# Retention in double steps of two batches, with the first weight's parts loaded and split later

## The edit

Steps now go by pairs of batches: (0, t) and (1, t) stand side by side, then (0, t+1) and (1, t+1), and likewise for batches 2 and 3. TensorE makes both scores, then both older outputs, then both updates. The states of two batches share one PSUM bank and one copy by ScalarE; the outputs of two batches share two banks, and those of the very last step have two others. Scores have four banks instead of three. The parts of w_in are loaded one by one behind the tiles of batches 2 and 3, and the places where ScalarE rounds them and GpSimd makes the remainders are set anew. In the last stage one copy of ScalarE (keep(2, 0)) moves ahead of the rounding of a gate. The number of matmuls and the bytes loaded stay the same. Only changed lines and their neighbours are shown.

```diff
@@ -174,7 +174,7 @@
         vdec = tables[:, P + NT * PAIRS:TABLES].rearrange("p (t c) -> p t c", t=NT)
-        ret = at("ret", c, [2, 2, PAIRS, P]); c += 2 * 2 * PAIRS * P
+        ret = at("ret", c, [4, 2, PAIRS, P]); c += 4 * 2 * PAIRS * P
         ret_tail = at("ret_tail", c, [2, 2, PAIRS, TAIL]); c += 2 * 2 * PAIRS * TAIL
...
@@ -194,8 +194,8 @@
         banks = [psum[:, i * BANK:(i + 1) * BANK] for i in range(8)]
-        ps_scores, ps_update = banks[0:3], banks[3]
-        ps_out0 = [psum[:, (4 + 2 * j) * BANK:(6 + 2 * j) * BANK].rearrange("p (b c) -> p b c", b=2) for j in range(2)]
+        ps_scores, ps_update = banks[0:4], banks[4]
+        ps_out0, ps_last = [psum[:, j * BANK:(j + 2) * BANK].rearrange("p (b c) -> p b c", b=2) for j in (6, 4)]
         ps_h, ps_t, ps_y = [psum[:, j * FF1:(j + 1) * FF1] for j in range(2)], banks[4:6], banks[6:8]
...
@@ -262,11 +262,16 @@
-        WIN_HI_AT, WIN_LO_AT = ((1, 4), (2, 0), (2, 1), (2, 2)), ((2, 2), (2, 3), (3, 0), (3, 2))
+        WIN_HI_AT, WIN_LO_AT = (11, 13, 15, 17), (13, 15, 17, 18)
...
-            return b * NT + t
+            return b // 2 * 2 * NT + 2 * t + b % 2
+        def tile_at(i):
+            g, r = divmod(i, 2 * NT)
+            return 2 * g + r % 2, r // 2
...
@@ -274,7 +279,7 @@
-            return step(b, t) + 1 - (b + t // FULL) // 2
+            return step(b, t) + 1 - b // 2 - (b % 2 if t == FULL else 0)
...
@@ -283,7 +288,7 @@
-            j = b * FULL + t
+            j = b // 2 * 2 * FULL + 2 * t + b % 2
             return j % TILE_SLOTS, j // TILE_SLOTS
...
@@ -308,15 +313,23 @@
-            return ret_tail[:, b % 2, h] if t == FULL else ret[:, step(b, t) % 2, h]
+            return ret_tail[:, b % 2, h] if t == FULL else ret[:, step(b, t) % 4, h]
...
-            return ps_scores[(2 * i + h) % 3]
-        def update(b, t):
-            return b * UPDATES + t
+            return ps_scores[(2 * i + h) % 4]
+        def out_banks(b, t):
+            return ps_last if (b // 2, t) == (BATCH // 2 - 1, NT - 1) else ps_out0
+        def state_of(g, t):
+            return g * UPDATES + t
+        def state_block(b, p, h):
+            return slice(p * P + (h + b) % 2 * HDIM, p * P + ((h + b) % 2 + 1) * HDIM)
...
@@ -360,26 +373,28 @@
             load_kv(0, 0)
-            for b in range(2):
-                for t in range(FULL):
+            for t in range(FULL):
+                for b in range(2):
                     if (b, t) != (0, 0):
...
                         load_kv(b, t)
-                load_qk(b, FULL)
-                load_tail_values(b)
-            for k in range(KM):
-                load_win(k)
-            for dst, src in ((idn, ident), (gln, g_ln)):
-                sp.dma_start(dst[:], src).then_inc(consts_in, 16)
-            for b in range(2, BATCH):
-                for t in range(FULL):
+            load_qk(0, FULL)
+            load_qk(1, FULL)
+            load_tail_values(0)
+            for t in range(FULL):
+                for b in range(2, BATCH):
...
                     load_kv(b, t)
+                load_win(t)
+            load_tail_values(1)
+            for b in range(2, BATCH):
...
                 load_qk(b, FULL)
+            for dst, src in ((idn, ident), (gln, g_ln)):
+                sp.dma_start(dst[:], src).then_inc(consts_in, 16)
             for i in range(K1 // 2):
...
@@ -461,7 +476,7 @@
                     return
-                if b == 0:
+                if b < 2 and t:
                     pool.wait_ge(qdec_made, t)
...
@@ -471,11 +486,10 @@
-            for b in range(BATCH):
-                for t in range(NT):
-                    decayed(b, t)
-                    if (b, t) in WIN_LO_AT:
-                        lo_win(WIN_LO_AT.index((b, t)))
+            for i in range(STEPS):
+                decayed(*tile_at(i))
+                if i in WIN_LO_AT:
+                    lo_win(WIN_LO_AT.index(i))
...
@@ -518,7 +532,7 @@
-            pool.wait_ge(x_ready, NT)
+            pool.wait_ge(x_ready, step(0, 1) + 1)
             hi_x(0)
...
@@ -555,20 +569,20 @@
-            def keep_state(b, t):
-                u = update(b, t)
-                act.wait_ge(update_done, u + 1)
-                if u >= STATES:
-                    act.wait_ge(out_done, step(*divmod(u - STATES, UPDATES)) + 2)
-                act.activation(state[:, u % STATES, :], ps_update, ACT.Copy).then_inc(state_ready, 1)
+            def keep_states(g, t):
+                d = state_of(g, t)
+                act.wait_ge(update_done, 2 * (d + 1))
+                if d >= STATES:
+                    was, of = divmod(d - STATES, UPDATES)
+                    act.wait_ge(out_done, step(2 * was + 1, of + 1) + 1)
+                act.activation(state[:, d % STATES, :], ps_update, ACT.Copy).then_inc(state_ready, 1)
...
                 t0, nq = SEQ_TILES[t]
-                i = step(b, t)
-                act.wait_ge(out_done, i + 1)
+                act.wait_ge(out_done, step(b // 2 * 2 + 1, t) + 1)
                 act.activation(acts[:, :, b * SEQ + t0:b * SEQ + t0 + nq].rearrange("p (c b) q -> p c b q", c=2),
-                               ps_out0[i % 2][:, :, 0:2 * nq].rearrange("p b (c q) -> p c b q", c=2),
+                               out_banks(b, t)[:, :, b % 2 * 2 * P:b % 2 * 2 * P + 2 * nq].rearrange("p b (c q) -> p c b q", c=2),
                                ACT.Copy).then_inc(x_ready, 1)
...
@@ -583,14 +597,21 @@
             act.activation(st(0, VAR), minus_half[:], ACT.Copy)
-            for b in range(BATCH):
+            for g in range(BATCH // 2):
                 for t in range(NT):
-                    if (b, t) != (0, 0):
-                        keep_x(*divmod(step(b, t) - 1, NT))
+                    for b in range(2 * g, 2 * g + 2):
+                        if (g, t) == (0, 0):
+                            break
+                        if (g, t) != (0, 1):
+                            keep_x(*tile_at(step(b, t) - 2))
+                        if step(b, t) in WIN_HI_AT:
+                            hi_win(WIN_HI_AT.index(step(b, t)))
                     if t < UPDATES:
-                        keep_state(b, t)
-                    if (b, t) in WIN_HI_AT:
-                        hi_win(WIN_HI_AT.index((b, t)))
+                        keep_states(g, t)
+                    if (g, t) == (0, 0):
+                        keep_x(0, 0)
+                        keep_x(1, 0)
+            keep_x(BATCH - 2, NT - 1)
             keep_x(BATCH - 1, NT - 1)
...
@@ -730,7 +751,7 @@
                 if i > 1:
-                    for k in range(3):
+                    for k in range(1 if i == 2 else 0, 3):
                         keep(i, k)
...
@@ -738,6 +759,8 @@
                     hi_gate(i, q - 1)
+                if i == 1:
+                    keep(2, 0)
                 hi_gate(i, 3)
@@ -772,9 +795,9 @@
                 causal_of = mask[at_rows, at_rows].unsqueeze(1).to_broadcast([nq, PAIRS, nq])
-                if i >= 2:
-                    dve.wait_ge(out_done, i - 1)
+                if i >= 4:
+                    dve.wait_ge(out_done, i - 3)
                 for h in range(2):
...
@@ -797,15 +820,15 @@
             decayed_values(0, 0)
-            for b in range(BATCH):
-                for t in range(NT):
-                    if (b, t) == (BATCH - 1, NT - 1):
-                        lo_x(0)
-                    mask_scores(b, t)
-                    if step(b, t) + 1 < STEPS:
-                        decayed_values(*divmod(step(b, t) + 1, NT))
-                    if b == 0 and t + 2 < NT:
-                        decay_of(t + 2)
+            for i in range(STEPS):
+                b, t = tile_at(i)
+                if i == STEPS - 1:
+                    lo_x(0)
+                mask_scores(b, t)
+                if i + 1 < STEPS:
+                    decayed_values(*tile_at(i + 1))
+                if b == 0 and t + 2 < NT:
+                    decay_of(t + 2)
             lo_x(1)
...
@@ -953,7 +976,7 @@
             for _ in range(WARM):
-                pe.matmul(ps_out0[1][:, 0, 0:BANK], zeros[:, 0:P], zeros[:], start=True, stop=True)
+                pe.matmul(banks[7], zeros[:, 0:P], zeros[:], start=True, stop=True)
             pe.wait_ge(zeroed, 5)
...
@@ -962,9 +985,10 @@
-            def out_of(i, p, h, nq):
-                return ps_out0[i % 2][rows_of((h + p) % 2), p % 2, p // 2 * nq:(p // 2 + 1) * nq]
+            def out_of(b, t, p, h, nq):
+                at_col = b % 2 * 2 * P + p // 2 * nq
+                return out_banks(b, t)[rows_of((h + p) % 2), p % 2, at_col:at_col + nq]
...
@@ -975,9 +999,9 @@
                     pe.wait_ge(*qk_landed(b, t))
-                if i >= 1:
-                    pe.wait_ge(masked, 2 * i - 1)
+                if i >= 2:
+                    pe.wait_ge(masked, 2 * (i - 1))
                 for p in range(PAIRS):
...
@@ -989,49 +1013,57 @@
             def updates(b, t):
-                u = update(b, t)
```

(62 more changed lines are left out.)

## The computation

```python
scores = scale * np.matmul(q, k.transpose(0, 1, 3, 2))
Dmat = np.where(rel >= 0, gamma[:, None, None] ** rel[None, :, :], 0.0)
x = np.matmul(scores * Dmat, v)                # then tokens x 512
h = x @ w_in                                   # 512 -> 1024
sm = exp(h - max) / (sum + 1e-9)
ln = layernorm(h * sm) * g_ln
x = ln @ w_out                                 # 1024 -> 512
h = x @ w_in2                                  # 512 -> 2048
g = where(h >= 1, h, where(h <= -1, 0, (h + 1) ** 2 / 4))
out = g @ w_out2                               # 2048 -> 512
```

## Baseline

| what | before |
|---|---|
| profiled execution | 662.16 us, its span 660.3 us |
| TensorE busy over the span | 648.1 us (98%) |
| last retention matmul ends, first layer begins | 68.11 us |
| DMA in the retention stage (20 to 30 us) | 406 GB/s |
| TensorE's waits for GpSimd's scaled queries, first 110 us | 2.2 us in 3 waits |
| granted TensorE clock | 1.00 throughout |

### Its profile

One profiled execution on the slowest core, in us unless ns is written; L12 is line 12 of the kernel. 1 busy time (PEld: TensorE's weight loads), 2 busy tenths in 40 slices (PEclk: granted clock), 3 DMA queues, 4 the chain that ended last, 5 costly groups with the idle time before them and its releaser, 6 DMA issues.

```text
span 660.3 us, 10674 instructions
## 1 busy us (share of the span) xinstructions
PE 648.1 (98%) x4092; PEld 568.2 (86%) x4092; DVE 437.3 (66%) x682; ACT 267.9 (41%) x502; POOL 302.7 (46%) x229
## 2 busy tenths in 40 slices
PE   7999999999989999999999999999999999999998
PEld 5888888888878888998999999989999999999996
DVE  5679785184174177037777777777777767777777
ACT  1353566266166256134334433443343333333331
POOL 3468157547377226315544544356445432222232
PEclk9999999999999999999999999999999999999999
DMA  8997404662784607053454444644444558545412
GB/s 326 404 406 266 129 0 167 248 255 108 292 283 145 287 1 287 0 176 138 171 200 191 178 175 176 247 199 176 175 180 182 201 186 314 205 200 199 183 65 95
DMA packets 31009, 129.03 MB, mean 195 GB/s; under 512 B 2800, under 2 KB 12272, under 8 KB 22768
## 3 DMA queue, kind: packets, MB, share of 16 engines
q1 hardware_dynamic: 30528, 128.01, 50.4%
q10 hardware_dynamic: 432, 0.36, 0.2%
HBM read 100.57 MB, written 27.79 MB: 194 GB/s over the span
## 4 chain that ended last, share of the span: by engine, by line
PE 86%; DMA 5%; POOL 4%; DVE 2%; ACT 1%; issue 1%; SPq 0%; ACTq 0%; POOLq 0%
PE psum L1159 29%; PE psum L1135 26%; PE psum L1048 13%; PE psum L1079 12%; DMA qk<-qk 3%; PE psum L1061 2%; PE psum L986 2%; PE psum L1022 1%; DMA o_by_pair<-outs 1%; POOL win L471 1%; POOL qk L467 1%; POOL pieces L501 1%; DMA outs_raw<-w_out 1%; PE psum L1016 1%; PE psum L1000 0%
## 5 line engine op out<-in xcount | busy, mean ns | idle before, releaser
L542 POOL TENSOR_TENSOR gs<-gate,gs 128x384 fp32r<-128x384 f32 x96 | 117.5, 1224 | 224.2 <-ACT gs L718 224.2
L1159 PE MATMUL psum<-o_ring,gs 128*128 128x512 f32 (+1 forms) x870 | 200.7, 389 | 0.0
L1159 PEld LDWEIGHTS psum<-o_ring,gs 128*128 128x128 f32 x870 | 162.2, 188 | 32.9 <-DVE acc L931 0.3
L1135 PE MATMUL psum<-toks,w_ring 128*128 128x384 f32 x1008 | 179.9, 335 | 1.1 <-ACT kept L695 1.1
L1135 PEld LDWEIGHTS psum<-toks,w_ring 128*128 128x128 f32 x1008 | 175.7, 188 | 3.8 <-ACT kept L695 1.7
L1048 PE MATMUL psum<-win,xs 128*128 128x512 f32 x432 | 103.2, 394 | 1.9 <-DVE xs L792 1.9
L718 ACT ACTIVATE gs<-gate 128x384 fp32r<-128x384 f32 x96 | 50.5, 526 | 129.2 <-DVE gate L913 129.2
L901 DVE TENSOR_TENSOR sums<-psum,kept 128x384 f32<-128x384 f32 x72 | 40.1, 558 | 86.1 <-PE psum L1135 85.9
L1048 PEld LDWEIGHTS psum<-win,xs 128*128 128x128 f32 x432 | 79.8, 188 | 18.2 <-DVE xs L792 2.2
L913 DVE SCALAR_TENSOR_TENSOR gate<-sums,gate 128x384 f32<-128x384 f32 x72 | 88.2, 1225 | 2.5
L1079 PE MATMUL psum<-lnT,wout 128*128 128x512 f32 x384 | 88.2, 390 | 0.0
(11 more groups left out here) (80 smaller groups left out, 607.5 us busy)
## 6 DMA issues: line engine op xcount, KB each, us to landing
w_ring<-w_by_pair SPq DMA_DIRECT2D x24, 1792.0 KB, 8.8
o_ring<-o_by_pair SPq DMA_DIRECT2D x24, 1024.0 KB, 4.8
w_by_pair<-pieces SPq DMA_DIRECT2D x8, 1792.0 KB, 8.2
kv<-kv SPq DMA_DIRECT2D x16, 512.0 KB, 13.7
o_by_pair<-outs SPq DMA_DIRECT2D x8, 1024.0 KB, 10.2
qk<-qk SPq DMA_DIRECT2D x15, 512.0 KB, 14.0
out<-acc SPq DMA_DIRECT2D x17, 256.0 KB, 6.7
outs_raw<-w_out SPq DMA_DIRECT2D x8, 512.0 KB, 5.9
```

The lines of the kernel that those rows point to most:

```text
L542: pool.tensor_tensor(gs[i % 2][q][:, 1, :], gate[:, n % 2], gs[i % 2][q][:, 0, :].bitcast(F32), ALU.subtract).then_inc(gate_lo, 1)
L1135: last = pe.matmul(bank, w_ring[j][:, w, a, k, :], toks[g % 2][:, t, b, k, :], start=(first and k == 0 and (w, t) == (0, 0)), stop=(last_o ...
L1159: last = pe.matmul(ps_o[(m + part) % 4][:, to], gs[j][q][:, x, cols], o_ring[j][:, w, c, to], start=(c == 0 and (x, w) == (0, 0)), stop=(c ...
```

## On the chip

Run time went up by 0.87%.

The changed kernel takes 668.63 us (median of 6 runs, from 666.57) against 662.13 for the kernel before beside it: a ratio of 1.0087, 95% interval 1.0065 to 1.0109. It is slower, as forecast, but by about 6 us and not by 2, and outside the range given. One disturbed execution (1307.53 us) stands in that median and not in the ratio.

A forecast was written before the change was run, and what follows sets the result against it. The prediction took TensorE to bound retention, up to 68.1 us, and the next stage. Its terms, -1.0 (new order) + 4.1 (stand) - 1.1 (early copy), gave +2.0 us, so 664.1 us, range 661.9 to 666.3.

The forecast's parts named there:

- the direction: Whole kernel: slower, chance 0.67; within 0.2% 0.22; faster 0.11.
- The chain: From pair t=2's outputs, batches 2 and 3: two copies, rounding, remainder, tail's query scaling; 5.7 us, about 5.5 without contention.
- a stand of 4.1 us: Before the last tail's queries TensorE has 1.4 us of work, then stands still about 4.1 us, which goes through.
- loads at about 400 GB/s through the whole stage: Retention: loads run at about 400 GB/s throughout, with their bytes unchanged.
- -1.0 for the order: Retention's double steps: an estimated net gain of 1.0 us from the new order.
- -1.1 for the early copy: Last stage, product 1 copied early: takes away at most the 1.1 us its matmuls wait for such copies.
- 2.1 us of idle time: Start of retention: pair t=2 wants its second tile some 2 us before the loads bring it; 2.1 us idle.
- 0.9 us of issue: TensorE in retention before the change: 0.9 us of issue, which a better order could win beside 2.2 us of waits.

## Looking back

### Why the direction was right and the size too small

**The main cause: TensorE stands still for 3.7 us before the last tail's scores, and behind that its clock is halved for a few us.** GpSimd makes the remainder of w_in's fourth part ahead of scaling the last tail's queries (the last 64 positions of batch 3), and the remainder waits for a rounding on ScalarE that stands behind the copies of late outputs. With that one remainder put behind the last tail, and all else of the change kept, the kernel took 663.25 us instead of 668.63, or 1.0013 of before instead of 1.0087. With the old order of steps and only that part made late, it took 668.96 us, 1.0101 of before. So neither the pairs of batches nor the shared banks are needed for the loss.

**The chain was forecast rightly.** The prediction added two copies, a rounding, a remainder and the scaling to 5.5 us, took off 1.4 us of work that TensorE has meanwhile, and named a stand of 4.1 us; in the trace the chain takes 5.2 us (60.84 to 66.04) and the stand 3.7. It follows from program order: the scaling is listed behind the remainder, so the queries wait for it although they have landed (no load is under way from 62 to 66 us, DMA share 0.00). The prediction has loads at about 400 GB/s through the whole stage; before, too, they are nearly over at 60 us (48 GB/s from 60 to 70), which changes nothing in its sum.

**What failed is the price of the stand.** The sum, -1.0 for the order, +4.1 for the stand and -1.1 for the early copy, took some 5 us of work behind the stand at their old durations; it has no term for a lower clock. The trace shows a granted clock of 0.64 on the mean of 66 to 74 us, and the last outputs of two full tiles take 3.32 us where the same work took 1.90. With TensorE kept at work by four unused matmuls during the stand, the clock stayed at 1.00 and the way from the last scores to the first layer took 5.16 us instead of 7.85: 2.7 us of the loss are the clock alone. In the old order with the late part that way took 4.70 us against 3.09 before, 1.6 us more, behind a stand of 4.8. The Trainium skill, page "TensorE: Matmul & The Clock Gate", section "What's actually happening", says that this clock has two states only, 1.2 and 2.4 GHz, and that the chip picks one by how busy the engine has been; the trace agrees, 0.64 being a mean over both. Its section "HAM oscillation — how this bites in real kernels" tells of waits between bursts of matmuls after which each burst starts at the lower clock; the 3.7 us stand and the 2.7 us behind it are such a case.

**A second fall was missed as well.** Near 194 us TensorE waits 2.1 us for a token tile, where before it waited 1.9 near 188. Behind it the clock fell in the changed kernel's profiled execution, and 24 matmuls took 7.36 us instead of 5.76: 1.6 us. It fell there too in the kernel with the remainder moved (7.39 us), and not in the profiled executions of the other kernels. That a slightly longer wait brings it is an argument, not shown: no run changed that wait alone. Nor is a fall peculiar to the new order: the kernel before, too, had a mean clock of 0.997 in 4 of its 18 executions (662.67 to 663.83 us), and 1.000 in the others (661.16 to 662.45); no trace shows where it fell in those. Five executions of the changed kernel, from 666.57 to 669.90 us, had mean clocks from 0.994 down to 0.987, so how long the clock stays low differs from one to the next.

**The new order won less than forecast.** The prediction expected 2.1 us of idle time where the third pair wants its second tile, and a net gain of 1.0 us from the double steps. Without the stand and the clock's 2.7 us the first layer would begin at 73.89 - 3.7 - 2.7 = 67.5 us against 68.11: 0.6 us won, an estimate. With the remainder moved it began at 68.92 us, for TensorE then waited 1.3 us for the last tail's mask on VectorE; less that wait it is 67.6. The idle time at the start came mostly earlier than forecast: 2.6 us for the first pair's second tile, where the old order waits 1.6 and 1.2, and 0.7 us at the third pair. With the wait of 2.6 us the clock fell to 0.58 and 0.57 from 10 to 14 us, which the prediction did not foresee either. In the changed kernel this cost nothing at the end of retention: the third pair's second queries landed only at 20.20 us, and TensorE had still to wait for them. The old order's 0.9 us of issue, counted among what a better order could win, became 3.0 us, all on the chain that ended last; that is 2.1 us more than before.

**The early copy was right, if a little small.** "At most 1.1 us" was forecast, the wait of the second layer's matmuls for such copies. From the second layer's first matmuls to its second full round the trace of before needs 315.31 - 283.34 = 31.97 us and that of the changed kernel 321.60 - 290.87 = 30.73: 1.2 us less. Alone in the old kernel the copy gave 660.82 us against 662.24, 0.9978 of before.

The sum of the two traces: 3.7 (stand) + 2.7 (clock behind it) + 1.6 (second fall) - 0.6 (order) - 1.2 (copy) = 6.2 us; the spans differ by 666.6 - 660.3 = 6.3. The -0.6 is what is left of retention's 5.8 us, so it is no check; the other terms are read by themselves. Against the forecast +2.0 us these terms are 4.2 more: 2.7 for the clock behind the stand, 1.6 for the second fall and 0.4 for the order, less 0.4 for the stand and 0.1 for the copy. That the second fall came in the execution that was profiled is chance in part.

### What to carry to other kernels

Before filler work is put into an engine's list, follow what that work waits for: behind it in the list stands everything that the bottleneck engine will want next. Count the other engine's work ahead of the awaited link against what the bottleneck still has to do, and take the difference as a stand. Then price the stand twice: look at the granted clock behind it, and read the durations of the following matmuls at the lower level.

### What the runs showed that was not expected

A stand of 3.7 us cost 2.7 us more in matmuls behind it, and one of 4.8 us in the old order 1.6 us more, with a clock of 0.57 from 70 to 74 us. So the longer stand cost less behind it. Four useless matmuls in the stand of 3.7 us gave that part back, without starting the last scores any earlier.

TensorE also shows short gaps for which the profile names no other engine: 3.0 us in five places of the changed kernel (1.6 at L1050, 0.9 at L1024, 0.5 at L1042), against 0.9 us in one place before. The trace says a little more. They come behind the 465th, 590th, 714th, 839th and 964th matmul, every 124 or 125, in all three profiled kernels of the new order, whatever line is at work there; the one gap of the old order comes behind its 341st in its three profiled kernels, on the same count. That speaks for TensorE's own list of instructions and not for another engine's work. Each begins 1.2 to 2.2 us behind the start of a 16 KB transfer on the page's instruction queue q8, so instructions that arrive late are a possible cause. This is an argument, not shown: no run was made for it, and in the old order most such transfers pass without a gap.
